# Chunked attention with scores and values in 64x64 tiles, without the masked quarter, ahead of two MLPs

## What was changed

- A chunk's 128 tokens are cut into two halves of 64. Of the four 64x64 quarters of a head's scores, the one with late keys and early queries is all zero under the mask, and is neither computed nor read. For two of the four pairs (`LATE_FIRST`) the host exchanges the token halves of values and products, and GpSimd writes the decayed keys exchanged, now in two instructions instead of one.
- A head's scores are one matmul of 64 keys by 128 queries and one of 64 by 64. The values are likewise one with 128 and one with 64 columns, each over 64 tokens. One group per head (`begin`, with the state's part) stands ahead of the update, the other (`finish`) behind it.
- VectorE writes the diagonal (`place_own`) into `a_sb` before the scores are there, then copies the scores of the two same-half quarters over it where the mask says so (`same_scores`). ScalarE copies the quarter that needs no mask (`cross_scores`). The two masking passes and the eight additions go.
- The results of the pairs lie in PSUM at other places, and the transposes wait for the result and the state of the chunk before.
- Each engine's program is one function of one block. Each engine loads the flag behind its own last instruction and branches by itself; before, the block ended, and then all engines loaded the flag.

The core of the diff, with changes of indentation left out:

```diff
-        a_sb = sb("a_sb", [P, 2, NT])
+        a_sb = sb("a_sb", [P, 2 * NT])
+        ident_half = sb("ident_half", [P, HC])
+        before_half = sb("before_half", [P, HC])
...
+HC = C // 2
+LATE_FIRST = (2, 3)
+CROSSED = (1, 2)
+IN_TURN = (0, 1, 3, 2)
+def half(j, n):
+    return HEADS[1 - n if j in LATE_FIRST else n]
+def own_half(j, hh):
+    return 1 - hh if j in LATE_FIRST else hh
 def out_rows(j, hh):
-    return HEADS[hh if j < 2 else 1 - hh]
+    return HEADS[1 - hh if j in CROSSED else hh]
...
 # GpSimd, keys(c)
-    nc.gpsimd.tensor_tensor(pairs(k_dec[c % 2][:, :]), pairs(part_k(c % 2)), after[:, :, 1:CW],
-                            ALU.mult).then_inc(k_dec_done, 1)
+    raw, to = pairs(part_k(c % 2)), k_dec[c % 2]
+    nc.gpsimd.tensor_tensor(pairs(to[:, :])[:, 0:2, :], raw[:, 0:2, :], after[:, 0:2, 1:CW],
+                            ALU.mult).then_inc(k_dec_done, 1)
+    nc.gpsimd.tensor_tensor(blocks(to, WHOLE, 2 * C + HC, (C, 2), (-HC, 2), (1, HC)),
+                            raw[:, 2:4, :].rearrange("p j (n t) -> p j n t", n=2),
+                            after[:, 2:4, 1:CW].rearrange("p j (n t) -> p j n t", n=2),
+                            ALU.mult).then_inc(k_dec_done, 1)
...
+# ScalarE
+def cross_scores(c):
+    wait(act, aa_done, c + 1)
+    wait(act, y_done, c)
+    wait(act, x_lo_done, c - raw_chunks)
+    nc.scalar.activation(blocks(a_sb, WHOLE, a_cross_at(0, 0), (NT, 2), (1, 2 * HC)),
+                         blocks(att_ps, WHOLE, cross_at(0, 0), (cross_at(1, 0) - cross_at(0, 0), 2), (1, 2 * HC)),
+                         ACT.Copy).then_inc(cross_done, 1)
...
 # VectorE
-def scores(c):
-    wait(dve, aa_done, c + 1)
-    wait(dve, masks_made, 2)
-    for hh in range(2):
-        nc.vector.tensor_tensor(pairs(a_banks[hh][:, :]), pairs(a_banks[hh][:, :]),
-                                before[:, :, :].to_broadcast([P, NJ, C]), ALU.mult).then_inc(a_masked, 1)
-def add_own(c):
-    wait(dve, a_masked, (c + 1) * 2)
+def place_own(c):
     wait(dve, own_done, c + 1)
     wait(dve, y_done, c)
-    for j in value_order(c):
-        for hh in range(2):
-            cols = slice(j * C, (j + 1) * C)
-            h = hh * NJ + j
-            nc.vector.scalar_tensor_tensor(a_sb[:, hh, cols], ident[:, :], own[:, h:h + 1], a_banks[hh][:, cols],
-                                           ALU.mult, ALU.add).then_inc(a_ready, 1)
+    wait(dve, masks_folded, 4)
+    ids = blocks(ident_half, WHOLE, 0, (0, 2), (0, NJ), (1, HC))
+    sums = blocks(own, WHOLE, 0, (NJ, 2), (1, NJ), (0, HC))
+    nc.vector.tensor_tensor(blocks(a_sb, WHOLE, 0, (NT, 2), (HC, NJ), (1, HC)), ids, sums,
+                            ALU.mult).then_inc(own_placed, 1)
+def same_scores(c):
+    wait(dve, aa_done, c + 1)
+    wait(dve, y_done, c)
+    wait(dve, cross_done, c + 1)
+    wait(dve, own_placed, c + 1)
+    seen_by = blocks(before_half, WHOLE, 0, (0, 2), (0, NJ), (1, HC)).bitcast(I32)
+    nc.vector.copy_predicated(blocks(a_sb, WHOLE, 0, (NT, 2), (HC, NJ), (1, HC)), seen_by,
+                              blocks(att_ps, WHOLE, 0, (same_at(1, 0), 2), (HC, NJ), (1, HC))).then_inc(a_ready, 1)
...
 # TensorE
 def transpose_keys(c):
     wait(pe, masks_made, 2)
-    wait(pe, k_dec_done, c + 1)
-    wait(pe, a_ready, c * H)
+    wait(pe, k_dec_done, 2 * (c + 1))
+    if c > 0:
+        wait_result(pe, c - 1)
+    wait(pe, state_ready, kept(c))
+    wait(pe, a_ready, c + 1 if beside(c) else c)      # beside(c) is False for every c
...
 def scores(c):
...
-    for j in range(NJ):
-        cols = slice(j * C, (j + 1) * C)
-        for hh, rows in enumerate(HEADS):
-            last = nc.tensor.matmul(a_banks[hh][:, cols], k_dec[b][rows, cols],
-                                    r_dec[b][rows, cols], start=True, stop=True)
+    for n in range(2):
+        for j in IN_TURN:
+            for hh, rows in enumerate(HEADS):
+                to, at = half(j, n), j * C + n * HC
+                keys = k_dec[b][rows, j * C + to.start:j * C + to.stop]
+                if n == 0:
+                    out_ps = blocks(att_ps, to, same_at(hh, j), (cross_at(hh, j) - same_at(hh, j), 2), (1, HC))
+                    asked = blocks(r_dec[b], rows, j * C, (HC, 2), (1, HC))
+                else:
+                    out_ps = att_ps[to, same_at(hh, j):same_at(hh, j) + HC]
+                    asked = r_dec[b][rows, at:at + HC]
+                last = nc.tensor.matmul(out_ps, keys, asked, start=True, stop=True, skip_group_check=True)
     last.then_inc(aa_done, 1)
...
+def add_values(c, j, hh, n, start, to=None):
+    h, rows, tokens = 2 * j + hh, out_rows(j, hh), half(j, n)
+    if n == 0:
+        weighed = blocks(a_sb, tokens, a_same_at(hh, j), (a_cross_at(hh, j) - a_same_at(hh, j), 2), (1, HC))
+    else:
+        weighed = a_sb[tokens, a_same_at(hh, j):a_same_at(hh, j) + HC]
+    ...
+    y = y.rearrange("p (n c) -> p n c", n=2) if n == 0 else y[:, HC:C]
+    return nc.tensor.matmul(y, v, weighed, start=start, stop=True, skip_group_check=True)
+def begin(c):
+    b = c % 2
+    wait(pe, a_ready, c + 1)
+    if c > 0:
+        wait_result(pe, c - 1)
+        wait(pe, k_nat_ready, kept(c + 1))
+    wait(pe, state_ready, kept(c))
+    wait_v(pe, c)
+    if not restarts(c):
+        for j in IN_TURN:
+            for hh, rows in enumerate(HEADS):
+                nc.tensor.matmul(y_part(j, out_rows(j, hh)), state[rows, j, :], r_dec[b][rows, j * C:(j + 1) * C],
+                                 start=j != 2, stop=False, skip_group_check=True)
+    ...
+    for j in IN_TURN:
+        for hh in range(2):
+            ...
+            last = add_values(c, j, hh, own_half(j, hh), restarts(c) and j != 2)
+    ...
+    last.then_inc(y_begun, 1)
 def finish(c):
...
+    wait(pe, y_begun, c + 1)
+    for j in IN_TURN:
+        for hh in range(2):
+            ...
+            last = add_values(c, j, hh, 1 - own_half(j, hh), False)
+    ...
     last.then_inc(y_done, 1)
...
 elif stage == "finish":
-    finish(c)
-    if keeps(c):
-        update(c)
+    begin(c)
+    if keeps(c):
+        update(c, False)
+    finish(c)
...
-        program(chunked=True)
-        bad = nc.values_load(w_flag[0:1, 0:1], min_val=-P, max_val=0)
-        with nc.If(bad != 0):
-            general_attention()
-            program(chunked=False)
+        with nc.Block() as block:
+            @block.sync
+            def _(sp):
+                main.sp(sp)
+                sp.wait_ge(flag_set, 1)
+                bad = sp.value_load(w_flag[0:1, 0:1], min_val=-P, max_val=0)
+                with sp.If(bad != 0):
+                    ...
+                sp.wait_ge(stored, main.all_stored)
+            # scalar, vector, tensor, gpsimd: main.<engine>, then the same wait, load and branch
```

More of the change, by code:

```diff
@@ L52, with sync, scalar, vector @@
 RAW_TILES = 1
+class EnginePrograms:
+    def sync(self, f):
+        self.sp = f
+    def scalar(self, f):
+        self.act = f
+    def vector(self, f):
+        self.dve = f
+    def tensor(self, f):
+        self.pe = f
+    def gpsimd(self, f):
+        self.pool = f
 def main_tiles():
@@ L76, in between, with beside, transpose_step, cross_step @@
     return FINISH[c - 1] + round(share * (FINISH[c] - FINISH[c - 1]))
+def beside(c):
+    return False
+def transpose_step(c):
+    return between(c, 0.19)
+def cross_step(c):
+    return between(c, 0.38) + 1
+def place_step(c):
+    return between(c, 0.5)
+def same_step(c):
+    return between(c, 0.65)
+def queries_step(c):
+    return FINISH[c - 1]
 def by_step(*stages):
@@ L95, in kept, with blocks @@
     return c - c // CPB
+def half(j, n):
+    return HEADS[1 - n if j in LATE_FIRST else n]
+def own_half(j, hh):
+    return 1 - hh if j in LATE_FIRST else hh
 def out_rows(j, hh):
-    return HEADS[hh if j < 2 else 1 - hh]
-def value_order(c):
-    return (KC, 0, 1, 2) if c == 0 else range(NJ)
+    return HEADS[1 - hh if j in CROSSED else hh]
+def blocks(t, rows, at, *dims):
+    row = t[:, :].ap[0][0]
+    return bass.AP(t[:, :].tensor, rows.start * row + at, [[row, rows.stop - rows.start], *map(list, dims)])
 def restarts(c):
@@ L255, in program @@
             aa_done = att("aa_done")
+            y_begun = att("y_begun")
             y_done = att("y_done")
@@ new lines, in program, with load_rkw, load_v, load_slot @@
+            block = EnginePrograms()
+            block.flag_set, block.stored, block.all_stored = flag_set, stored, 16 * (stores[-1] - 1 + KC)
+            @block.sync
+            def _(sp):
+                def load_rkw(c):
+                    wait(sp, r_dec_done, c - 1)
+                    wait(sp, k_dec_done, 2 * (c - 1))
+                    wait(sp, prod_done, c - 1)
+                    sp.dma_start(rkw[c % 2][:, :], rkw_in[c]).then_inc(rkw_loaded[c % 2], 16)
+                def load_v(c):
+                    wait(sp, y_done, c - 1)
+                    wait(sp, u_done, kept(c - 1))
+                    wait(sp, own_done, c - 1)
```

(246 more changed lines are left out.)

1227 lines of the change are left out of this document (545 added, 682 removed).

## The program it belongs to

```python
# B, H, S, D = 4, 8, 768, 48
for t in range(S):
    kt, vt, rt, wt = k[:, :, t], v[:, :, t], r[:, :, t], w[:, :, t]
    cur = einsum('bhd,bhe->bhde', u[None] * kt, vt)
    y[:, :, t] = einsum('bhd,bhde->bhe', rt, state + cur)
    state = wt[..., None] * state + einsum('bhd,bhe->bhde', kt, vt)
x = y.transpose(0, 2, 1, 3).reshape(B * S, H * D)            # 3072 x 384
h = x @ w_in                                                 # 384 x 2048
g = where(h >= 1, h, where(h <= -1, 0, (h + 1) ** 2 / 4))
x = g @ w_out                                                # 2048 x 384
h = x @ w_in2
out = (h * sigmoid(1.702 * h)) @ w_out2
```

## Baseline

| what | value |
|---|---|
| median of three runs | 918.06 us |
| profiled execution, its own time | 919.81 us |
| its span in the trace | 918.0 us |
| TensorE matmul busy | 898.2 us (98%) |
| VectorE busy | 505.9 us (55%) |
| ScalarE busy | 419.2 us (46%) |
| GpSimd busy | 120.8 us (13%) |
| mean granted TensorE clock | 0.993 |
| chain that ended last, PE acc L986 and PE hid L959 | 42% and 41% |
| chain, the attention lines L894, L927, L911, L941, L880 | 2%, 2%, 1%, 1%, 1% |

### Its profile

One profiled execution on the slowest core, in us unless ns is written; L12 is line 12 of the kernel. 1 busy time (PEld: TensorE's weight loads), 2 busy tenths in 40 slices (PEclk: granted clock), 3 DMA queues, 4 the chain that ended last, 5 costly groups with the idle time before them and its releaser, 6 DMA issues.

```text
span 918.0 us, 14517 instructions
## 1 busy us (share of the span) xinstructions
PE 898.2 (98%) x5456; PEld 769.2 (84%) x5456; DVE 505.9 (55%) x894; ACT 419.2 (46%) x792; POOL 120.8 (13%) x99
## 2 busy tenths in 40 slices
PE   7899999999999999999999999999999999999996
PEld 4798999999999788888888888888888888888885
DVE  6889776776786767665355643343333333343332
ACT  3666655555545554544466642332332332333322
POOL 4534221111221121110012200000000000000000
PEclk9999999999999999999999999999999999999998
DMA  9542332322423422310053410200200200200001
GB/s 359 226 128 85 108 114 69 94 69 83 146 68 98 133 68 68 103 35 5 6 156 102 127 29 1 69 0 1 70 1 1 69 1 1 69 1 0 35 1 38
DMA packets 37533, 65.06 MB, mean 71 GB/s; under 512 B 2960, under 2 KB 26064, under 8 KB 37456
## 3 DMA queue, kind: packets, MB, share of 16 engines
q1 hardware_dynamic: 37456, 64.07, 21.5%
HBM read 52.36 MB, written 9.44 MB: 67 GB/s over the span
## 4 chain that ended last, share of the span: by engine, by line
PE 90%; DVE 1%; ACT 0%; issue 0%; DVEq 0%; ACTq 0%
PE acc L986 42%; PE hid L959 41%; PE att L894 2%; PE att L927 2%; PE att L911 1%; PE att L941 1%; PE att L880 1%; DVE g_lo L780 0%; DVE att L704 0%; DVE act_r L770 0%; DVE suffix L669 0%; DVE w_raw_r L748 0%; ACT squares L551 0%; ACT x_r L574 0%; ACT acc_out L654 0%
## 5 line engine op out<-in xcount | busy, mean ns | idle before, releaser
L959 PE MATMUL hid<-x_r,w_hi 128*128 128x512 f32 (+2 forms) x1248 | 357.3, 368 | 0.0
L959 PEld LDWEIGHTS hid<-x_r,w_hi 128*128 128x128 f32 x1248 | 228.9, 188 | 33.5
L986 PE MATMUL acc<-g_hi,w_hi 128*128 128x512 f32 (+2 forms) x624 | 236.0, 378 | 0.7 <-DVE g_lo L780 0.7
L986 PE MATMUL acc<-g_hi,w_raw_r 128*128 128x512 f32 (+2 forms) x624 | 230.1, 369 | 0.0
L986 PE MATMUL acc<-g_lo,w_hi 128*128 128x512 f32 (+2 forms) x624 | 230.0, 369 | 0.0
L959 PE MATMUL hid<-x_r,w_raw_r 128*128 128x512 f32 (+2 forms) x624 | 229.9, 368 | 0.0
L780 DVE TENSOR_TENSOR g_lo<-act_r,g_hi 128x512 fp32r<-128x512 f32 (+2 forms) x208 | 142.4, 685 | 67.8 <-PE acc L986 56.7
L581 ACT ACTIVATE g_hi<-act_r 128x512 fp32r<-128x512 f32 (+2 forms) x208 | 122.8, 590 | 115.3 <-DVE act_r L774 65.9
L774 DVE TENSOR_TENSOR act_r<-hid,act_r 128x512 f32<-128x512 f32 x96 | 66.4, 692 | 176.2 <-ACT act_r L607 176.2
L602 ACT ACTIVATE act_c<-hid,one_half 128x384 f32<-128x384 f32 (+3 forms) x123 | 72.4, 588 | 157.6 <-PE hid L959 148.1
L607 ACT ACTIVATE act_r<-hid 128x512 f32<-128x512 f32 x96 | 57.4, 598 | 189.7 <-PE hid L959 189.6
(11 more groups left out here) (76 smaller groups left out, 551.2 us busy)
## 6 DMA issues: line engine op xcount, KB each, us to landing
rkw<-in_rkw SPq DMA_DIRECT2D x23, 770.5 KB, 4.4
vv<-in_v SPq DMA_DIRECT2D x24, 640.0 KB, 3.9
w_raw<-in_weights SPq DMA_DIRECT2D x32, 384.0 KB, 5.3
x_scratch<-acc_out SPq DMA_DIRECT2D x24, 192.0 KB, 2.5
rkw<-x_scratch SPq DMA_DIRECT2D x24, 192.0 KB, 3.7
out<-acc_out SPq DMA_DIRECT2D x5, 768.0 KB, 3.7
x_r<-x_r SPq DMA_DIRECT2D x46, 48.0 KB, 2.3
out<-acc_out SPq DMA_DIRECT2D x3, 256.0 KB, 2.1
```

Source lines behind the costliest of these rows:

```text
L959: last = nc.tensor.matmul(h, w, x[:, kc, part, 0:t.width], start=kc == 0 and n == 0, stop=kc == KC - 1 and n == 2)
L986: last = nc.tensor.matmul(acc, w, g[:, f % WR, 0:t.width], start=f == 0 and n == 0, stop=f == FS - 1 and n == 2)
```

## A guess before measuring

The prediction took TensorE, busy for 98% of the span, as the bound. Savings of 5 us (scores and values), 1 us (first chunk) and 3 us (end) summed to 9 us, giving 909 us, range 902 to 916.

## Measured

Slower: a run takes 0.59% more time than it did.

The kernel after takes 922.94 us (median of four runs, 921.15 to 924.84), the kernel before beside it 917.76 us: 1.0059 times as long, with a 95% interval of 1.0039 to 1.0080. It is slower by 0.6%.

What follows compares the result with a forecast made beforehand.

Steps and rivals of the forecast that it cites:

- follow each other without waits: Around the attention steps, TensorE's groups were said to run without waits, with TensorE busy for 98% of the span.
- three savings: Scores and values over 24 chunks 5 us, ahead of the first chunk 1 us, end of the span 3 us.
- its case for a slower end: Records cost issue, 0.3 us more per group, and waiting transposes stall TensorE: 14 us more, 4 us saved, 928 us; chance 0.06.
- VectorE's saved work: Two masking passes and eight additions a chunk go; claimed to be worth something only ahead of the first chunk.
- Scores and values: On TensorE, short records at about 20 ns save 0.32 us a chunk, less 0.1 us: 0.22 us, over 24 chunks 5 us.
- the split around the update: On TensorE, dividing the group around the update was claimed to cost 0.1 us a chunk.
- The fear that a record needs 27 ns to start: In TensorE's scores and values: if no record starts faster than every 27 ns, both save nothing.
- The first chunk: Ahead of it, one placement and one masked copy replace eight additions of 2.16 us; its result comes 1 us earlier.
- The end: Behind the last eviction, 7.8 us before: loading the flag on each engine beside the last store saves about 3 us.

## Afterwards

### Why the change made the kernel slower where a gain was forecast

**The measured cause.** The change puts its transposes of the keys into the columns of PSUM that hold the result of the chunk before, and so makes them wait for that result's low part and for the new state. TensorE runs all in one order, so the MLP products behind the transposes wait too: six times for the result, 10.7 us in all, and once 0.7 us for the state. With these six transposes one step later, and the scores and copies of their chunks moved behind them where they would collide, the kernel took 912.86 us instead of 922.94, and was faster than the kernel before (917.07 beside it). With the two waits alone put into the kernel before, it took 932.47 us. The first shows that the waits, with what follows them in the clock, are what turned a gain into a loss, the second that they need nothing else of the change.

**The step that failed: that around the attention steps TensorE's groups "follow each other without waits", so that the new wait of the transposes stands in the sum at nothing.** The prediction said that the time ends faster, 909 us in a range of 902 to 916, from three savings alone. It named the new wait only in its case for a slower end, to which it gave 0.06, and even there the 14 us were all for small records (0.3 us for each of two groups in 24 chunks), a cost that did not come. The wait measured 10.7 us for the result and 0.7 us for the state. The prediction took the order of the steps from one chunk in the middle, at 241 to 252 us. There, in the kernel before, the low part of the result ended at 246.17 and the transposes began at 246.88, so the wait would have cost nothing. In the first 180 us this isn't so. The first four of the six waits stand in tiles of 128 and 256 tokens, in which a step is shorter than in those of 384, while the way from the values through eviction, state and low part is as long as ever; and in three of the six cases, both in tiles of 384 among them, a tile has just ended and its accumulators are read first. The trace of before held it all: six transposes began 1.1, 1.1, 2.9, 1.8, 1.1 and 1.8 us ahead of the end of that low part, 9.8 us in all, as much as the whole gain that was forecast (9 us). Reading the two rows for every chunk instead of for one would have shown it.

Nor were the attention steps without waits before the change: at the state's part TensorE waited 2.0 us up to 44.67, right behind VectorE's additions, and 1.7 us at the scores of the second chunk. The forecast took VectorE's saved work to be worth something only ahead of the first chunk, and did not look at these waits. TensorE's waits other than those at the transposes fell from 11.1 to 7.6 us; how much of that is due to the work that VectorE no longer does isn't shown.

**What a wait costs beyond itself.** Around two of the waits TensorE was busy for 1.29 of 4 us and for 1.25 of 3 us, and in the next stretches the granted clock was 0.50 and 0.59, where it had been 0.99 and 1.00: 1.2 instead of 2.4 GHz, which lost 1.4 to 1.5 us each. This is not new with the change: the kernel before has two such stretches as well, one of them behind a wait of 2.0 us at 44.67, where the clock was 0.60. With the waits alone in the kernel before there are four, and the kernel took 15.4 us longer, where its transposes waited 10.8 us. With the later transposes there is none, though TensorE still waited 2.1 and 1.8 us at other places. The page "TensorE: Matmul & The Clock Gate" of the Trainium skill ("What's actually happening") says that a gate sets the clock to half or full by how busy TensorE has been of late; here the clock fell to half behind stretches in which it was less busy, which agrees.

**Scores and values: right in size by luck, wrong in their parts.** The prediction gave 0.22 us a chunk, 5 us in all; in the chunk read from the trace it is 0.24 us, scaled up 5.6 us. It put 0.16 us on each of scores and values and took off 0.1 us for the split around the update. The scores gave 0.19 us and the values nothing (0.93 us against 0.92); the state, which the forecast left out, gave 0.11 us, and the update lost 0.05 us. The fear that a record needs 27 ns to start was wrong: four records of 64 columns, one in each quarter of the array, start every 57 ns, as four of 128 columns start every 110 ns, so columns still count, 14 ns for a short record. What the values lose is at the edges. Where state and values follow each other with tiles of one shape, 0.09 us lie between the last start and the next; where the update's 128x64 tiles follow the values or stand ahead of them, it is 0.15 us, twice a chunk because the values are split around it. From the state's 64x64 tiles to the 128x64 tiles of the values before the change it was 0.20 us, which is what the state gained. The page "TensorEngine Tiling (Array Packing)" of the Trainium skill ("Key Properties") says that a change of tiling mode drains TensorE; the trace agrees, at 0.06 to 0.11 us for each.

**The first chunk: missed.** One us was forecast, none came: the first MLP product starts at 14.85 us instead of 14.78. VectorE is done 1.3 us earlier, but the values now all stand behind one masked copy, and TensorE needs from 12.1 to 14.2 us for them, where before it worked them off between the additions. A chain of eight pieces had overlapped with its user; one big piece doesn't.

**The end: right in kind, a little small.** About 3 us were forecast. From the last eviction to the end of the span there are 5.06 us instead of 7.74, and with the old ending put back into the kernel after there were 6.8 us, and it took 925.17 us instead of 922.94.

**The sum of what the runs show.** The two profiled executions both have two stretches in which TensorE works at half clock, so they can be compared part by part: all of TensorE's waits in the profile +7.9 us (19.0 and 11.1; those at the transposes +11.4, the others -3.5), its busy time -3.9 us (894.3 and 898.2), the end -2.7 us. That makes +1.3 us, and the spans differ by 1.4 us (919.4 and 918.0). The busy time falls by less than the 5.6 us of scores, values and state; where the rest went isn't traced. The medians are 5.2 us apart, 3.8 us more. No profile was kept of the other executions, so this part stays open; more stretches at half clock in those of after would fit it, and the profile with the old ending, otherwise the same kernel, has three instead of two.

### What to carry to other kernels

When a change lets two steps share a buffer, look for the new wait in the trace of before, and do it for every round of the loop: for each, is the step that must now wait already behind the one that frees the buffer, and by how much? On an engine that runs in one order such a wait is paid by all that stands behind it, and here the clock took more after it. Here the new wait could be moved out of reach by one step in the schedule, and with that done the same change was a gain.

### What the runs showed of the hardware

- Four float32 records with 64x64 weights and 64 columns, one in each quarter of the array, start every 57 ns; with 128 columns every 110 ns. The number of records did not limit them.
- A change between tile shapes cost 0.15 to 0.20 us from the last start to the next, against 0.09 us without one.
- Waits around which TensorE was busy for 1.25 of 3 us, or 1.29 to 2.36 of 4 us, were followed by stretches at a granted clock of 0.50 to 0.69, in the kernel before too (0.60 behind a wait of 2.0 us). Other waits, of 1.8 and 2.1 us, were not. With the six waits moved away TensorE never worked at half clock in the profile.
